# Output gate: exponential and a wide reciprocal in place of the sigmoid and a scaling on GpSimd

## The edit

The sigmoid becomes exp(-o) in place. `finish` then takes (exp(-o) + 1) * den, its reciprocal over 128x320, and the product with y, all on VectorE; `den` itself is no longer inverted and GpSimd's `scale` is gone. In the steady batches the two `open` steps come behind `values` of chunk 3 and one group of mix units, instead of ahead of `inter`. The tiny exps that restored the table are gone.

```diff
@@ steady_steps
-        if c == OGRP:
-            steps += [("open", 1), ("open", 2)]
         steps += [*next(left), ("inter", c)]
         if c < NC - 1:
             steps.append(("update", c))
-        steps += [("values", c, 0), ("values", c, 1), *next(left), ("combine", c), *next(left)]
+        steps += [("values", c, 0), ("values", c, 1), *next(left)]
+        if c == OGRP:
+            steps += [("open", 1), ("open", 2)]
+        steps += [("combine", c), *next(left)]
@@ gpsimd
-            def scale(b, c):
-
-                pool.wait_ge(o_opened, 2 * b + 1 + c // OGRP)
-                pool.wait_ge(inv_made, b * NC + c + 1)
-                pool.tensor_tensor(o_sb[:, c], o_sb[:, c], den[:, :].unsqueeze(2).broadcast_to((P, H, D)),
-                                   ALU.mult).then_inc(scale_made, 1)
@@ scalar
-                act.activation(o, o, ACT.Sigmoid).then_inc(o_opened, 1)
-
-            def exp_table(half):
-
-                act.activation(table[:, half:half + 1], ident[0:BH, 0:1], ACT.Exp)
+                act.activation(o, o, ACT.Exp, scale=-1.0).then_inc(o_opened, 1)
@@ vector
                 dve.tensor_scalar(den[:, :], den[:, :], 1.0, None, ALU.max).then_inc(den_made, 1)
+
+            def finish(b, c):
+
+                if first(b) and c == NC // 2:
+
+                    dve.wait_ge(v_split, 1)
+                dve.wait_ge(o_opened, 2 * b + 1 + c // OGRP)
                 dve.wait_ge(den_made, b * NC + c + 1)
-                dve.reciprocal(den[:, :], den[:, :]).then_inc(inv_made, 1)
-
-            def finish(b, c):
-
-                if first(b) and c == NC // 2:
-
-                    dve.wait_ge(v_split, 1)
+                dve.scalar_tensor_tensor(out=o_sb[:, c], in0=o_sb[:, c], scalar=1.0,
+                                         in1=den[:, :].unsqueeze(2).broadcast_to((P, H, D)),
+                                         op0=ALU.add, op1=ALU.mult).then_inc(scale_made, 1)
                 dve.wait_ge(scale_made, b * NC + c + 1)
+                dve.reciprocal(o_sb[:, c], o_sb[:, c]).then_inc(inv_made, 1)
+                dve.wait_ge(inv_made, b * NC + c + 1)
                 dve.tensor_tensor(x_sb[:, c].rearrange("p (h n) -> p h n", n=D), y_sb[:, :, 0:D], o_sb[:, c],
                                   ALU.mult).then_inc(x_made, 1)
```

More of the change, by code:

```diff
@@ L187, in mlstm_channel_mix @@
         decays_sb = scratch[0:BH, 0:2 * (NC - 1) * P]
-        table = sb("table", [BH, 2])
         m_end = sb("m_end", [BH, NC])
@@ L535, in run @@
                             g_arrived(*later)
-                        scale(ab, a[0])
-                        if later:
                             mask(*later)
@@ L609, in run @@
                         open_gates(ab, 1)
-                        if isinstance(ab, int):
-                            exp_table(1)
-                    elif kind == "open" and not (isinstance(ab, int) and ab == B - 1):
+                    elif kind == "open" and ab < B - 1:
                         open_gates(ab + 1, 0)
-                        exp_table(0)
                     elif kind == "z":
@@ L911, in combine @@
                 dve.tensor_scalar(den[:, :], den[:, :], 1.0, None, ALU.max).then_inc(den_made, 1)
-                dve.wait_ge(den_made, b * NC + c + 1)
-                dve.reciprocal(den[:, :], den[:, :]).then_inc(inv_made, 1)
             def finish(b, c):
@@ L919, in finish @@
                     dve.wait_ge(v_split, 1)
+                dve.wait_ge(o_opened, 2 * b + 1 + c // OGRP)
+                dve.wait_ge(den_made, b * NC + c + 1)
+                dve.scalar_tensor_tensor(out=o_sb[:, c], in0=o_sb[:, c], scalar=1.0,
+                                         in1=den[:, :].unsqueeze(2).broadcast_to((P, H, D)),
+                                         op0=ALU.add, op1=ALU.mult).then_inc(scale_made, 1)
                 dve.wait_ge(scale_made, b * NC + c + 1)
+                dve.reciprocal(o_sb[:, c], o_sb[:, c]).then_inc(inv_made, 1)
+                dve.wait_ge(inv_made, b * NC + c + 1)
                 dve.tensor_tensor(x_sb[:, c].rearrange("p (h n) -> p h n", n=D), y_sb[:, :, 0:D], o_sb[:, c],
```

## The computation

```python
h_tilde = np.einsum('bhde,bhe->bhd', C, qt)
nq = np.einsum('bhd,bhd->bh', n, qt)[:, :, None]
denom = np.maximum(np.abs(nq), 1.0)
o = 1.0 / (1.0 + np.exp(-o_gate[:, :, t]))
y[:, :, t] = o * h_tilde / denom
```

```python
xt = x.transpose(0, 2, 1)
h = xt @ U @ V
u = x + h.transpose(0, 2, 1)
ch = np.maximum(u @ w_ch1, 0.0) @ w_ch2
return (u + ch).astype(np.float32)
```

## Baseline

| what | value |
| --- | --- |
| time, median of 3 runs | 419.9 us (419.34 to 420.04) |
| the profiled execution | 421.62 us, span in the profile 419.8 us |
| TensorE (PE) busy | 379.5 us, 90% |
| PE weight loads busy | 358.8 us, 85% |
| VectorE (DVE) busy | 186.4 us, 44% |
| ScalarE (ACT) busy | 154.5 us, 37% |
| GpSimd (POOL) busy | 121.3 us, 29% |
| chain that ended last | PE 79%, DVE 10%, DMA 4%, ACT 4% |

### One profiled run, no edit

The page is one execution under the profiler, slowest core; times in us unless marked ns, Lnnn a source line. Parts: engine busy times, 40 slices in busy tenths (PEclk is TensorE's granted clock), DMA queues, the critical chain, the costliest instruction groups (busy, mean ns, idle before and its releaser), DMA issues.

```text
span 419.8 us, 6558 instructions
## 1 busy us (share of the span) xinstructions
PE 379.5 (90%) x2530; PEld 358.8 (85%) x2530; DVE 186.4 (44%) x365; ACT 154.5 (37%) x383; POOL 121.3 (29%) x135
## 2 busy tenths in 40 slices
PE   0598586599999999999999999999999997999997
PEld 0487576479999999889999999799999996899997
DVE  7225645655532553564523553565335433432330
ACT  0464437144453650243437430454533501221210
POOL 0227877202531430232342512034423300000000
PEclk9999999999999999999999999899999999799999
DMA  4899874323346135225532433332440000000001
GB/s 128 272 276 294 297 207 140 95 84 90 92 160 182 33 112 164 65 83 163 171 99 102 132 99 108 105 93 91 128 145 2 0 33 16 2 0 34 16 2 47
DMA packets 25390, 45.78 MB, mean 109 GB/s; under 512 B 3767, under 2 KB 19407, under 8 KB 25359
## 3 DMA queue, kind: packets, MB, share of 16 engines
q1 hardware_dynamic: 25359, 45.36, 35.3%
HBM read 41.32 MB, written 4.03 MB: 108 GB/s over the span
## 4 chain that ended last, share of the span: by engine, by line
PE 79%; DVE 10%; DMA 4%; ACT 4%; issue 2%; SPq 1%; POOL 0%; DVEq 0%; POOLq 0%; ACTq 0%
PE ps_intra L687 11%; PE ps_mlp L777 8%; PE ps_mlp L779 8%; PE ps_mlp L778 8%; PE ps_mlp L757 7%; PE ps_scores L674 7%; PE ps_mlp L758 6%; PE ps_mlp L759 6%; PE ps_mlp L725 4%; PE ps_inter L697 4%; PE ps_mlp L761 3%; PE ps_mlp L762 3%; PE ps_update L708 2%; PE ps_mlp L744 2%; DMA block<-block_in 2%
## 5 line engine op out<-in xcount | busy, mean ns | idle before, releaser
L944 DVE SCALAR_TENSOR_TENSOR h_lo<-ps_mlp,h_hi 128x384 fp32r<-128x384 f32 x80 | 43.7, 548 | 77.5 <-ACT h_hi L595 77.5
L777 PE MATMUL ps_mlp<-w_down_hi,h_hi 128*128 128x320 f32 x240 | 75.7, 315 | 0.4 <-DVE ut_lo L939 0.4
L595 ACT ACTIVATE h_hi<-ps_mlp 128x384 fp32r<-128x384 f32 x80 | 38.8, 487 | 98.1 <-PE ps_mlp L762 98.1
L779 PE MATMUL ps_mlp<-w_down_hi,h_lo 128*128 128x320 f32 x240 | 74.2, 309 | 0.0
L778 PE MATMUL ps_mlp<-w_down_lo,h_hi 128*128 128x320 f32 x240 | 74.2, 309 | 0.0
L577 ACT ACTIVATE probs<-g_max,gate_cols 128x128 f32<-128x128 f32 x192 | 59.8, 390 | 30.4 <-PE ps_intra L687 26.3
L687 PE MATMUL ps_intra<-v_sb,probs 128*128 128x41 f32 x384 | 57.3, 315 | 4.5 <-DVE probs L890 3.2
L687 PEld LDWEIGHTS ps_intra<-v_sb,probs 128*128 128x128 f32 x384 | 55.1, 227 | 6.6 <-DVE probs L890 4.0
L757 PE MATMUL ps_mlp<-ut_hi,w_up_hi 128*128 128x384 f32 x160 | 57.1, 357 | 0.4 <-DVE h_lo L944 0.3
L758 PE MATMUL ps_mlp<-ut_lo,w_up_hi 128*128 128x384 f32 x160 | 55.0, 344 | 0.0
L759 PE MATMUL ps_mlp<-ut_hi,w_up_lo 128*128 128x384 f32 x160 | 54.8, 343 | 0.0
(11 more groups left out here) (79 smaller groups left out, 516.3 us busy)
## 6 DMA issues: line engine op xcount, KB each, us to landing
g_max<-gate_rows SPq DMA_DIRECT2D x24, 512.0 KB, 4.8
qk_sb<-qk_pairs SPq DMA_DIRECT2D x48, 160.0 KB
q_all<-q_heads SPq DMA_DIRECT2D x24, 180.0 KB, 2.6
v_sb<-v_rows SPq DMA_DIRECT2D x24, 164.0 KB, 3.4
k_sb<-k_rows SPq DMA_DIRECT2D x24, 160.0 KB, 2.6
o_sb<-o_rows SPq DMA_DIRECT2D x24, 160.0 KB, 3.6
out<-out_sb SPq DMA_DIRECT2D x24, 160.0 KB, 1.8
scratch<-w_up SPq DMA_DIRECT2D x3, 640.0 KB, 10.5
```

Of the source, the lines that this page charges most:

```text
L595: act.activation(out_ap, in_ap, func).then_inc(mlp_hi, 1)
L777: pe.matmul(o, h_hi[:, m, ts], w_down_hi[:, m], start=(m == 0), stop=False)
L779: last = pe.matmul(o, h_lo[:, m, ts], w_down_hi[:, m], start=False, stop=(m == NM - 1))
L944: dve.scalar_tensor_tensor(out=h_lo[:, m], in0=bank(use, BT), scalar=0.0, in1=h_hi[:, m].bitcast(F32), op0=ALU.max, op1=ALU.subtract).then ...
```

## Timing with the edit

The kernel now needs 0.85% more time.

The changed kernel is slower. Its first timing gave a median of 424.2 us (421.67 to 425.15, 4 runs) against 419.97 us for the kernel before, a ratio of 1.0085 with a 95% interval of 1.0047 to 1.0124. A second timing, on another chip and with more executions, gave 424.69 us (422.92 to 425.76) against 420.0 us, a ratio of 1.0112 (1.0077 to 1.0147). The prediction was 420.3 us, range 418.6 to 422.6: the time lies above it.

The account below looks back on a forecast made before the run. The prediction took TensorE to bound the kernel (busy 92.5 of 94 us from 81 to 175 us). Its terms summed as 419.9 - 0.8 + 0.3 + 0.6 + 0.8 - 0.5 = 420.3 us, range 418.6 to 422.6.

Parts of the forecast that it names:

- That ScalarE's removed work was hidden: From 81 to 175 us TensorE bounds, so removing fourteen table loads (1.28 us in all) and gate-DMA waits gains little.
- the sum credited 0.5: TensorE's pause behind ScalarE's removed work: at most 0.3 us credited a batch, entered in the sum as -0.5 us.
- The reciprocal at 1.7 us: Wide reciprocal in finish, estimated from narrow ones: 0.2 + 312 x 0.0049 = 1.7 us for 320 elements.
- The waits for x at the ends of the steady batches, 0.2 us each and 0.6 us in all: End of batch 1: new finish ends at 171.8 against z at 171.76 us; about +0.2 us in each of three batches.
- the product as 0.5 us: Product in finish, uncontended without GpSimd's scaling: 0.5 us, against an average of 1.08 us before.
- -0.8 us for a shorter chain: Batch 0: narrow reciprocal out of five earlier links at 0.12 us, and VectorE's weight split unslowed by GpSimd: together -0.8 us.
- +0.3 us at its end: End of batch 0: path from 78.44 us to the product's end moves from 80.93 to 81.2 us, so +0.3 us.
- 0.8 us for late freed PSUM banks in mid-batch: Mid-batch: longer blocks of VectorE delay the freeing of PSUM banks; 0.8 us allowed in all.
- The sum: Whole kernel: 419.9 - 0.8 + 0.3 + 0.6 + 0.8 - 0.5 = 420.3 us, no measurable change.
- The strongest way to slower: Wide reciprocal takes 2.7 us at all four batch ends (+4 x 0.9 at most), mid-batch delay partly hidden: 423 us; slower 0.34.
- That added work on VectorE costs wherever it stands: Rival in both re-placing experiments: VectorE's added 50 us costs in any place; time stays above 423, then above 428 us.

## Looking back

### Why the prediction was wrong

The main cause of the slowdown is the wide reciprocal on VectorE, 2.15 us in each of 24 chunks, on the only way from the denominator to x. With it replaced by a copy the changed kernel took 418.7 us instead of 424.69 (kernel before: 420.0), and TensorE's waits for x, which z (the first matmuls of the mix) needs at the end of each batch, fell from 8.4 to 3.3 us. Point by point:

- **That ScalarE's removed work was hidden** was right. The change takes 19 us from ScalarE and gives TensorE 0.3 us, where the sum credited 0.5. But it was hidden by its place: with the sigmoid kept and only the openings (the two `open` steps) moved to the new place, the kernel took 430.4 us, because 7.5 us of loads and sigmoids then stood between `up` units, matmuls of the mix whose results ScalarE has to read. The change moves and lightens the openings together, and the two cancel: with the exp, early and late opening took 424.4 and 424.69 us.
- **The reciprocal at 1.7 us**, estimated from an 8-element reciprocal's 31 ns over a plain operation, was too short: 2.15 us. From 8 to 320 elements it grew by 1950 ns, 6.25 ns an element, not 4.9. A duration's small surplus over a 170 ns base was a poor measure of a slope.
- **The waits for x at the ends of the steady batches, 0.2 us each and 0.6 us in all**, are the term of the sum that failed most. They were 0.43 us at each of three ends with nothing beside VectorE (seen when GpSimd's `mask` for a later chunk was held back until x was written), and 1.5, 1.3 and 0.43 us in the trace of the second timing: 3.2 us. The longer reciprocal is enough for the step from 0.2 to 0.43. From the first operation on the denominator to the end of the product it took 2.89 us before, 3.69 with the mask held back, and 4.76 at the 1.5 us wait. The rest is contention with GpSimd, which the prediction credited only as a gain. It took GpSimd's scaling as gone and the product as 0.5 us, which is right (1.08 to 0.54 us). But the mask, which had been ordered behind that scaling, now starts when its data arrive. The mask and the product behind it then ran beside VectorE's small operations on the denominator (0.74 and 0.68 us instead of 0.17), or the mask beside the first operation of `finish` (1.37 instead of 0.49). Holding the mask back took the waits for x from 8.4 to 6.4 us and the ratio from 1.0112 to 1.0078; the waits are counted, while the intervals of the ratios overlap.
- **Batch 0: -0.8 us for a shorter chain, +0.3 us at its end.** Its wait for x grew from 4.36 to 5.15 us, by 0.8 us. The shorter chain did not show: z of batch 0 began at 82.1 to 82.3 us in two traces of the changed kernel, against 81.2 us in the trace before; with the sigmoid and only the openings of the later batches moved, which leaves batch 0 as it was, it began at 81.9, so this start itself varies by 0.7 us. Part of the -0.8 was that VectorE's splitting of weights would no longer be slowed by GpSimd's scaling; two such instructions ahead of the last chunks took 3.23 us together instead of 2.62, and why is not shown. In the last chunks VectorE was the later one: `finish` of chunk 4, now 3.5 us, ended at 77.17 us and `combine` of chunk 5 began at 77.23, 0.3 us later than before (0.1 us later in the second trace).
- **0.8 us for late freed PSUM banks in mid-batch** was too much: the changed kernel has no wait for `h_lo` (VectorE's reading of an `up` result, which frees its bank) at all. The margin is thin, though: with VectorE kept 5.9 us without a break, by an add and a reciprocal next to each `finish`, TensorE stood for 2.0 us six times and the kernel took 433.5 us.
- **The sum.** The waits for x rose from 4.4 to 8.4 us, z itself takes 0.1 us longer behind each steady wait, and 0.3 us behind the openings is gone: +4.0 us, where the prediction had +0.4. Term by term it missed 2.9 us at the steady ends and 1.3 us in batch 0, and gave 0.6 us too much to the banks and the openings together. Executions of equal mean clock (0.988) differ by 4.0 us too. The other 0.7 us of the 4.7 between the medians goes with the clock, as far as counts can show it: the kernel before ran 8 of 26 executions at a mean clock of 1.0, the changed kernel none of 9.
- **The strongest way to slower** named the right mechanism, a reciprocal longer than estimated at the four ends, and gave 423 us; it was counted too unlikely. But it reached 423 with 2.7 us for the reciprocal. With the measured 2.15 us the same working gives about 422, because it too left out the mask.

What stays open: why the half-clock stretches fall in some executions and not in others. Filling the two 1 us waits of TensorE in the last mix removed the stretch there in all three kernels that were profiled so, but by the ratios the time moved by only 0.4 to 0.9 us, within the intervals. Whether VectorE's 50 us could be placed with no cost is also open. Two other placings of the same reciprocals took 433.5 and 431.1 us. TensorE then waited at other places, for `h_lo` in the first and for x and the adds of the mix in the second, so the place matters. But VectorE was busy for 247.6 us in both, against 237.4 us in the changed kernel. That added work on VectorE costs wherever it stands foretold both times as well; what the 10 us more weigh was not separated from the place.

### What to carry to other kernels

Where TensorE is nearly always busy, a change on the other engines is worth only what it does to the last link before a wait: here 19 us less on ScalarE bought 0.3 us, and a way from the denominator to x that is longer by 0.8 us, or by 1.9 us where GpSimd's mask fell on it, cost 4 us over the four ends. Before an engine is relieved of a link, ask what was ordered behind that link, and where it will run now. An algebraic form that needs no wide reciprocal, (tanh(o/2) + 1) / 2 for the sigmoid, kept the light ScalarE and took 5 us off the changed kernel; with small filling matmuls in TensorE's waits it took 414.3 us, 1.4% less than the kernel before.

### What the hardware showed that was not expected

- A reciprocal of 128x320 in fp32 on VectorE takes 2.15 us, 4.4 times a product of the same size (0.49 us). GpSimd's work beside it did not lengthen it: 2152 to 2154 ns in all 24.
- Other operations on VectorE stretch when GpSimd works beside them: 8 elements took 0.74 us instead of 0.17, and 320 took 1.35 instead of 0.49. Which engine is lengthened goes with which began first: the add-multiply took 1.37 us where the mask had begun 0.06 us ahead of it (the mask took 1.09), and 0.49 us where it began 0.03 us ahead of the mask (the mask took 1.41). The Trainium skill, page "SBUF — State Buffer", section "Who interferes with whom", says that the two engines share one pair of ports, that an instruction of VectorE with two inputs in SBUF contends with one of GpSimd that reads SBUF, that one with a single SBUF input outside the two-port modes does not, and that issue order decides who blocks. The products and the add-multiply (two inputs), the reciprocal (one input) and the two orders here agree. The 8-element maximum, with a single input, took 0.68 us; no run here shows in which mode it ran.
- In batch 0 TensorE ran at half its later pace (16 scores matmuls in 2.08 us against 1.16 us) although the profile's rows give a granted clock of 1.00 there. With filling matmuls in its waits the pace rose to 1.16 us, the profile then showed a clock of 0.50 where the pace fell back (2.02 us), and the time was 4.2 us less than in the same kernel without them in batch 0 (418.52 to 414.3 us). The Trainium skill, page "TensorE: Matmul & The Clock Gate", section "What's actually happening", has idle TensorE at 1.2 GHz and busy TensorE at 2.4 GHz. The two paces agree with these two levels. So a granted clock of 1.00 ahead of the first recorded change should not be trusted without the matmuls' own durations.
- A wait of 1.8 us on TensorE in the mix stage was followed by some 6 us at a granted clock of 0.50, so one 2.15 us reciprocal there cost more than its own length: by estimate 1.8 us and half of 6 us.
